# Scoring the keys in two 64-column halves of the tensor array instead of one 128-column tile

### What is the reference?

```python
def _attn_ref(q, k, v, agents):          # q, k, v: 1 x 12480 x 128; agents: 1 x 49 x 128
    scale = 1.0 / np.sqrt(q.shape[-1])
    def sm(a, b):
        s = scale * (a @ b.transpose(0, 2, 1))
        s = s - s.max(-1, keepdims=True)
        e = np.exp(s)
        return e / (e.sum(-1, keepdims=True) + 1e-09)
    a2k = sm(agents, k)
    agent_v = a2k @ v
    q2a = sm(q, agents)
    return q2a @ agent_v

def _moe_ref(x, w_in, w_out):            # w_in 128 x 2048, w_out 2048 x 128
    h = x @ w_in
    g = np.where(h >= 1, h, np.where(h <= -1, 0.0, (h + 1) ** 2 / 4))
    return g @ w_out

def _moe2_ref(x, w_in, w_out, s, b):
    r = np.maximum(x @ w_in, 0.0)
    return (s * (r * r) + b) @ w_out

# reference: _moe2_ref(_moe_ref(_attn_ref(q, k, v, agents), ...), ...)
```

### Which lines change?

Each 128-key tile of the 12 full blocks is scored by two matmuls instead of one. Each has 64 keys as its stationary operand and the same 98 moving columns. The first writes partitions 0 to 63 of the score bank, the second partitions 64 to 127; the output's start partition decides which half of the array's columns a matmul uses. The last block's two 96-key tiles stay whole. The bank layout, the semaphores and all else are as before. `LOW` is 64.

```diff
                 for t in range(group_tiles(g)):
                     at = (g * GROUP - n * KV_TILES + t) * rows
-                    mm = pe.matmul(score_banks[g % SCORE_BANKS][0:rows, t * TWICE * n_agents:(t + 1) * TWICE * n_agents],
-                                   keys[:, at:at + rows], twice(agents_t[:], C), start=True, stop=True)
+
+                    for start in range(0, rows, rows if n == KV_BLOCKS else LOW):
+                        size = rows if n == KV_BLOCKS else LOW
+                        mm = pe.matmul(score_banks[g % SCORE_BANKS][start:start + size, t * TWICE * n_agents:(t + 1) * TWICE * n_agents],
+                                       keys[:, at + start:at + start + size], twice(agents_t[:], C), start=True, stop=True,
+                                       skip_group_check=True)
                 mm.then_inc(a_scored, 1)
```

### What did one profiled run look like?

One profiled execution on the slowest core, in us unless ns is written; L12 is line 12 of the kernel. 1 busy time (PEld: TensorE's weight loads), 2 busy tenths in 40 slices (PEclk: granted clock), 3 DMA queues, 4 the chain that ended last, 5 costly groups with the idle time before them and its releaser, 6 DMA issues.

```text
span 1105.2 us, 16412 instructions
## 1 busy us (share of the span) xinstructions
PE 1091.7 (99%) x5157; PEld 915.8 (83%) x5157; DVE 915.3 (83%) x1456; ACT 923.7 (84%) x1745; POOL 841.6 (76%) x1231
## 2 busy tenths in 40 slices
PE   9999999999999999999999999999999999999998
PEld 8867888888888888888888888888888888888886
DVE  4777888889888888888889888888888888888876
ACT  3276888888888888888888888888888888888887
POOL 3555888788788788788788788788788788788760
PEclk9998999999999999999999999999999999999999
DMA  9700000000000000000000000000000000000000
GB/s 367 287 1 1 1 19 20 1 20 19 1 20 19 1 19 20 1 20 19 1 19 20 1 20 19 1 19 19 3 18 19 10 11 19 13 7 10 10 1 19
DMA packets 11863, 30.84 MB, mean 28 GB/s; under 512 B 1568, under 2 KB 8192, under 8 KB 11264
## 3 DMA queue, kind: packets, MB, share of 16 engines
q1 hardware_dynamic: 11776, 29.79, 7.6%
HBM read 23.40 MB, written 6.39 MB: 27 GB/s over the span
## 4 chain that ended last, share of the span: by engine, by line
PE 97%; DVE 1%; ACT 1%; issue 0%; DMA 0%; SPq 0%; ACTq 0%; DVEq 0%
PE ps_y L541 8%; PE ps_h L559 8%; PE ps_h L578 8%; PE ps_h L580 8%; PE ps_o L609 8%; PE ps_h L579 8%; PE ps_h L560 8%; PE ps_y L542 8%; PE ps_o L610 8%; PE ps_y L543 8%; PE ps_o L611 8%; PE ps_h L446 2%; PE ps_job L424 2%; PE ps_o L472 1%; PE ps_y L472 1%; PE ps_job L432 1%
## 5 line engine op out<-in xcount | busy, mean ns | idle before, releaser
L1018 POOL TENSOR_TENSOR sb_g_lo<-sb_square,sb_g_hi 128x500 fp32r<-128x500 f32 x380 | 484.0, 1274 | 31.7
L882 DVE SCALAR_TENSOR_TENSOR ps_h<-sb_square,ps_h 128x500 f32<-128x500 f32 (+1 forms) x400 | 271.9, 680 | 119.4 <-ACT sb_square L672 118.4
L680 ACT ACTIVATE sb_g_hi<-ps_h 128x500 fp32r<-128x500 f32 (+1 forms) x400 | 235.1, 588 | 101.0 <-DVE ps_h L882 101.0
L864 DVE SCALAR_TENSOR_TENSOR sb_g_lo<-ps_h,sb_g_hi 128x500 fp32r<-128x500 f32 (+1 forms) x400 | 270.6, 677 | 20.2 <-ACT sb_g_hi L680 11.4
L869 DVE TENSOR_SCALAR sb_below<-ps_h 128x500 f32<-128x500 f32 (+1 forms) x380 | 256.7, 675 | 11.2 <-PE ps_h L560 9.9
L701 ACT ACTIVATE sb_relu<-ps_h 128x500 f32<-128x500 f32 (+1 forms) x400 | 235.3, 588 | 24.6 <-PE ps_h L580 11.3
L710 ACT ACTIVATE sb_square<-sb_relu 128x500 f32<-128x500 f32 (+1 forms) x400 | 245.6, 614 | 0.6
L672 ACT ACTIVATE sb_square<-sb_below 128x500 f32<-128x500 f32 (+1 forms) x380 | 233.7, 615 | 0.0
L1016 POOL TENSOR_SCALAR sb_g_hi<-sb_square 128x500 fp32r<-128x500 f32 x380 | 228.3, 601 | 0.0
L1015 POOL TENSOR_TENSOR sb_gate<-sb_ones 1x1 f32<-1x1 f32 x380 | 69.8, 184 | 152.2 <-ACT sb_square L710 150.8
L541 PE MATMUL ps_y<-sb_g_hi,sb_w_out_hi 128*128 128x500 f32 (+1 forms) x400 | 160.7, 402 | 1.2 <-DVE sb_g_lo L864 1.2
(11 more groups left out here) (109 smaller groups left out, 1266.7 us busy)
## 6 DMA issues: line engine op xcount, KB each, us to landing
sb_q_ring<-in_q SPq DMA_DIRECT2D x25, 250.0 KB, 2.8
sb_kv_ring<-in_k SPq DMA_DIRECT2D x12, 512.0 KB, 9.1
sb_kv_ring<-in_v SPq DMA_DIRECT2D x12, 512.0 KB, 15.7
out<-sb_out_ring SPq DMA_DIRECT2D x24, 250.0 KB, 2.1
sb_w_stage<-in_moe_w_out SPq DMA_DIRECT2D x2, 1024.0 KB, 11.7
sb_w_stage<-in_moe_w_in SPq DMA_DIRECT2D x1, 1024.0 KB, 17.8
sb_w_in<-in_moe_w_in SPq DMA_DIRECT2D x1, 1024.0 KB, 17.7
out<-sb_out_ring SPq DMA_DIRECT2D x1, 240.0 KB, 2.0
```

The source lines that it names most:

```text
L864: nc.vector.scalar_tensor_tensor(g1_lo[:, slot, 0:columns], h1_bank(n, place), 0.0, as_f32(g1_hi[:, slot, 0:columns]), ALU.max, ALU.subtra ...
L882: nc.vector.scalar_tensor_tensor(h, square1[:, place % WORK_RING, 0:width(n)], 1.0, h, ALU.min, ALU.add).then_inc(g1_summed, 1)
L1018: nc.gpsimd.tensor_tensor(g2_lo[:, place % SPLIT_RING, 0:columns], square, as_f32(hi), ALU.subtract).then_inc(g2_split, 1)
```

### How long did it take before?

| | |
|---|---|
| time, median of 3 runs | 1106.92 us (1106.76 to 1110.0) |
| time of the profiled execution | 1107.03 us |
| its span in the profile | 1105.2 us |
| mean granted TensorE clock | 0.995 of full |
| TensorE matmul busy | 1091.7 us, 99% of the span |
| TensorE weight load busy | 915.8 us, 83% |
| VectorE / ScalarE / GpSimd busy | 915.3 / 923.7 / 841.6 us |
| share of TensorE in the chain that ended last | 97% |
| share of line 446 (key scores) in it | 2% |

### What was expected?

It took 128-column weight loads to bound key scoring, then transfers at 410 GB/s. Overlapping halves save about 6 us, transfers leave 4 to 5, about 4 reach the end: 1103 us, range 1100.5 to 1117.

### What happened to the run time?

About level: a run takes 0.26% less time than it did.

The changed kernel takes 1105.07 us (median of 20 runs, 1102.86 to 1106.10), against 1106.96 us before (median of 20, 1104.17 to 1110.00). The ratio is 0.9974, with a 95% interval of 0.9965 to 0.9984: 0.26% faster (0.16 to 0.35%). The ratio goes by all runs: their means are 3.0 us apart (1107.57 and 1104.59), the medians 1.9 us. The profile of the changed kernel is that of its slowest run, 1106.10 us.

A forecast was written before the change was run, and what follows sets the result against it.

The forecast's parts named there:

- A float32 matmul is two passes, and loading 128 weight columns sets its pace, while 98 moving columns stream in 0.084 us: Key scoring, 5 to 28 us: a pass takes 0.115 us, set by its 128-column load; 98 moving columns need about 0.084.
- The two halves run side by side: Key scoring: matmuls on two column halves overlap, 0.17 us a tile against 0.23, saving about 6 us over 96 tiles.
- the forecast's other rival: Key scoring: streams overlap but four loads of 0.058 us go one after another, 0.23 us a tile, nothing changes; chance 0.25.
- the strongest way to slower: Key scoring: four streams per tile run in turn, 0.34 us against 0.23, adding 10 us, giving 1117 us; chance of slower 0.3.
- The scores end 4 to 5 us sooner: End of key scoring: transfers then bind, as twelve key blocks and the 1 MB load can't land before about 22 us.
- the forecast's sum: Key scoring: two streams per tile in each half, 2 x 0.084 = 0.17 us a tile against 0.23.
- The value matmuls move up with them, about 4 us at the end: Value matmuls, running without pause until 52.5 us, move up with the scores; transfers ending near 47 us just allow it.

### Why the prediction came out right, with a term mis-sized

The prediction was 1103 us, 4 us faster; measured were 1105.07 us against 1106.96, and by the ratio 0.26% (0.16 to 0.35%) faster. The main cause of the outcome: a key tile costs TensorE 0.18 us instead of 0.23, since streams on different halves of the array's columns run side by side, but of the 4.6 us that this saves on 96 tiles only 1.2 us reach the end of the start stage, because the transfers, at 410 GB/s before and after, are the next limit there: TensorE now waits 1.85 us for the seventh key block and 1.38 us for the first value block. About as much again comes from runs in which TensorE's clock rises late, which the kernel before pays for in full and the changed one takes up in its waits. The forecast did not know of that second part. So it is partly luck that the difference of the means, 3.0 us, comes near its 4 us, and its range, from 1100.5 to 1117 us, held the opposite outcome too.

- **A float32 matmul is two passes, and loading 128 weight columns sets its pace, while 98 moving columns stream in 0.084 us.** Right. In the kernel before, matmuls that load 126 columns and stream only 49 start a pass every 0.110 us, against 0.112 us for 128 loaded and 98 streamed. With all passes of the change put into one half of the columns they started 84 ns apart; with 49 instead of 98 moving columns in alternating halves a pass fell from 0.044 to 0.031 us.
- **The two halves run side by side.** Right, and it was the open question of the forecast. The same number and size of passes cost 0.085 us each when all were put into one half (which leaves out the scores of the upper keys) and 0.046 us in two; the kernel took 1118.45 us against 1105.07. The loads overlap too: the forecast's other rival, streams side by side but loads of 0.058 us one after another, had 0.23 us a tile and no gain, and a tile took 0.18 us. The case named as the strongest way to slower, four streams of a tile in turn and 1117 us, is just what the kernel with one half does. The Trainium skill's page "TensorEngine Tiling (Array Packing)", section "Key Properties", says that different tiles of the array can load weights and multiply in parallel; the traces agree, with starts 7 and 77 ns apart in turn. The same page of the Trainium skill gives up to 2x for a small dimension of 64, in its section "Theoretical Speedup". Between 64-column passes in one half and in two it was 0.085/0.046 = 1.8x here. Against the kernel before it was only 0.23/0.18 = 1.3x, as one 128-column matmul was bound by its weight load, at 0.112 us a pass, and not by a stream of 0.084 us that could be halved.
- **The scores end 4 to 5 us sooner.** Too much: 2.1 us. The forecast knew the 1 MB load among the key blocks and reckoned with the last block's landing alone. But TensorE first caught up with the transfers at the seventh block, waited 1.85 us there behind that load, and then still had six blocks at 0.18 us a tile to do, about 9 us; a wait in the middle can't be made good later when the pace behind it is the engine's own. The change itself made that landing later: the seventh block came at 16.20 us, against 15.17 us in the kernel before, with a 16 KB packet of instructions moved ahead of it, at 12.32 us, which in the kernel before came at 14.84 us, behind it; in every profile the first such packet goes with a load that lands about 1 us late. And a tile took 0.18 us, not the 0.17 of the forecast's sum, so that 96 tiles save 4.6 us and not 6.
- **The value matmuls move up with them, about 4 us at the end.** This is the step that failed. The first value block had landed at 27.67 us in the kernel before, 0.96 us ahead of its use, so the value matmuls could move up by no more than that. In the changed kernel it landed at 28.13 us behind the same bytes, and they began 0.46 us sooner, after a wait of 1.38 us. The forecast checked the last value block's landing and not the first one's. It also had them running without pause, while in the kernel before they stood still for 0.82 us on the maxima; that this went away is most of the rest of the 1.17 us by which the stage ended sooner. With the 1 MB load moved behind the keys the scores ended 0.8 us sooner still, the wait for the first value block grew to 1.59 us, and the time was 1104.29 us: within the spread of the changed kernel's.
- **What was not foreseen: the clock.** The lowest runs differ by 1.3 us (1104.17 and 1102.86), which is the start stage's 1.2; the means of the 20 runs by 3.0 us. Without the transposes that keep TensorE busy before the keys arrive, a profile of the kernel before has 24 passes at 0.213 us, its merge 2.4 us later and 1109.54 us; it is where 9 of 20 runs of the unmodified kernel before lie (1109.3 to 1110.0), and the changed kernel has none above 1106.10. The changed kernel without these transposes took 1104.06 us, and in its own profile with them the clock rose late too, at 7.15 us, which its wait for the seventh key block took up. Among the 85 further runs of the kernel before, those with the same mean granted clock fall into two groups 2.1 to 2.4 us apart, and without the transposes no run at these clocks is in the lower one. 39 of 67 such runs are in the upper groups; 39/67 of 2.3 us is 1.3 us, an estimate of what the late clock adds to the mean of the kernel before. With the start stage's 1.2 us that leaves 0.5 of the 3.0 us unexplained. No high run of the unmodified kernel was caught in a profile, so the lateness of the clock in them is inferred.

### What carries over to other kernels?

Where small float32 matmuls with a full 128-column weight load are bound by the loads and their moving side is short, splitting the weights into two column halves, alternating, lets two streams run at once: 0.23 to 0.18 us a tile here, in two stages. Then ask which transfer binds next, for the first block of the next stage as well as for the last, since a gain in the engine is only worth what the landings leave of it. A stage that waits for transfers anyway takes up a late clock at no cost, and one without slack hands all of it on; so compare such kernels over many runs, and compare runs of like mean granted clock and the lowest runs beside the medians.

### What did the runs show of the hardware beyond that?

- Matmuls of one column half seem to wait in line without holding up the other half. With four low-half tiles followed by four high-half tiles in program order, a pass still took 0.049 us between bank changes (two interleaved rows of starts, each 84 ns apart), where strict order would give about 0.073 (14 starts of 84 ns for 16 passes, an estimate). The trace does not name the half of a pass.
- In four column quarters TensorE stops for want of something to issue. Keys in four 32-column matmuls ran at 0.19 us a tile and then stood still five times for 1.8 to 3.5 us, 12.1 us in all, and the kernel took 1118.92 us. Each stretch between two stops had 126 matmul passes with as many weight loads, while the instruction queue moved five packets from 5 to 40 us:

```profile
q1 hardware_dynamic: 3686, 14.24, 101.5%
q8 instruction: 5, 0.08, 1.0%
```

  0.08 MB in five packets is 16 KB each, or 65 bytes for each of the 252 loads and passes of a stretch. Every one of the five stops ended 2.4 to 2.6 us after such a packet had started (the first packet at 10.42 us, TensorE again at 12.96). In halves, with the 1 MB load out of the keys' way, two stops of 0.66 and 0.72 us were seen, and they too ended 2.6 and 2.5 us after the start of a packet. That fits a TensorE that stands still until the packet with its next instructions is there. Whether a packet needs that long because the other queue holds the 16 transfer engines, at 101.5%, stays open; no run took the transfers away.
- The first packet goes with a delay of the data. In all 14 profiles the load under way when it was moved, or the next, landed 0.8 to 1.5 us late: in the kernel before a key block 2.62 us behind its forerunner instead of 1.28, in the changed kernel the 1 MB load 3.30 us instead of 2.5. With twice the key matmuls or more, spread over the halves, the first packet starts earlier, at 10.4 to 14.0 us instead of 14.8 and later, and falls ahead of the seventh key block: with the order of the key loads unchanged that block landed at 16.2 to 16.7 us in the seven kernels so changed and at 15.2 to 15.4 us in the five profiles of others. Behind most of the later packets no load was late, and why the first one differs is open.
- After a wait of 2 us in the scores the clock can fall. With the second MLP's weights loaded behind the values the wait was 2.05 us, the granted clock was 0.57 from 17 to 21 us, and the 64 passes behind the wait took 4.52 us instead of 2.92; with keys and values in halves it was 2.37 us, 0.57 from 16 to 20 us and 4.57 us; with 49 moving columns it was 4.18 us and 0.57 from 15 to 23 us. The changed kernel waited 1.85 us and its passes stayed at 2.92 us. But with keys and values in halves and two of the 1 MB loads moved TensorE waited 3.37 us for a value block, and the granted clock stayed 1.00. So the length of the wait alone does not settle it.
